# Attention feeding two MLPs: Phi's positive part on GpSimd, and a new order of the sums of x

## The diff under test

- GpSimd forms Phi's positive part as q + relu(-q) (phi_line) instead of ScalarE's second Relu (positive_q). ScalarE's exponential, which overwrites relu(-q), now waits for phi_line.
- TensorE turns the row factors (R) behind the first values of both heads, no longer between them, and ScalarE rounds R behind both passes of exp_rows(., 3, .).
- ScalarE copies the first rows' low half (low_first) ahead of the main part's (low_rows).
- VectorE's sum_x runs once per head, in two places, behind sum_first and a maximum; x_summed counts two per pair.

```diff
--- before.py
+++ after.py
@@ -386,7 +386,7 @@
             def store_x(p):
                 at = x_all_at(p)
                 x = x_all[:, at:at + S]
-                pool.wait_ge(x_summed, p + 1)
+                pool.wait_ge(x_summed, 2 * p + 2)
                 pool.wait_ge(q0_summed, p + 1)
                 pool.wait_ge(r_loaded[p % 2], 64 * (p // 2 + 1))
                 pool.tensor_tensor(x, x, r_rows[:, p % 2, :], ALU.mult).then_inc(x_stored, 1)
@@ -424,6 +424,14 @@
                 ph = phi[:, u].rearrange("p t (a d) -> p (t a) d", a=2)
                 pool.tensor_tensor(ph, ph, f_nat[:, u, :].rearrange("p (x o) -> p x o", o=1).to_broadcast([P, 2 * QT, D]), ALU.mult).then_inc(phi_scaled, 1)
 
+            def phi_line(p):
+                u = p % 2
+                pool.wait_ge(q_negated, p + 1)
+                if p >= 2:
+                    pool.wait_ge(turned[TAIL], p - 1)
+                q = nat[:, u, QT * P:2 * QT * P].rearrange("p (t c) -> p t c", t=QT)
+                pool.tensor_tensor(phi[:, u], q, phi_exp[:, :, :], ALU.add).then_inc(phi_line_done, 1)
+
             def phi_sum(p):
                 u = p % 2
                 pool.wait_ge(phi_line_done, p + 1)
@@ -434,6 +442,7 @@
             pool.tensor_scalar(qk[:, 0, EDGE:QCOLS], qk[:, 0, EDGE:QCOLS], -0.125, 1.0, ALU.mult, ALU.mult).then_inc(first_scaled, 1)
             pool.wait_ge(qk_loaded[0], 16)
             pool.tensor_scalar(qk[:, 0, 0:EDGE], qk[:, 0, 0:EDGE], -0.125, 1.0, ALU.mult, ALU.mult).then_inc(q_scaled, 1)
+            phi_line(0)
             for g in range(1, PAIRS + 2):
                 if is_pair(g - 1) and g >= 2:
                     scale_q(g - 1)
@@ -449,6 +458,8 @@
                     lo_weights((g - 9) // 2, 1)
                 if is_pair(g - 2):
                     phi_by_z(g - 2)
+                if is_pair(g - 1) and g >= 2:
+                    phi_line(g - 1)
                 if is_pair(g - 1):
                     round_vm(g - 1)
                 if is_pair(g - 2):
@@ -550,9 +561,11 @@
                     pe.wait_ge(low_done[C00], p + 1)
                     pe.wait_ge(vm_split, p + 1)
                     if p >= 1:
-                        pe.wait_ge(x_summed, p)
+                        pe.wait_ge(x_summed, 2 * p - 1)
                 else:
                     pe.wait_ge(low_done[C01], p + 1)
+                    if p >= 1:
+                        pe.wait_ge(x_summed, 2 * p)
                 for part, pt in enumerate((pt_hi, pt_lo)):
                     mm = pe.matmul(ps[:, x_at(a):x_at(a) + S - P], v_tile(u, a, 0), blocks(pt, a, 0, P, S), start=(part == 0), stop=False)
                 mm.then_inc(pv_done[0], 1)
@@ -646,8 +659,8 @@
                     scores(g - 1, 2)
                 if is_pair(g - 2):
                     first_values(g - 2, 0)
+                    first_values(g - 2, 1)
                     turn(g - 2, R)
-                    first_values(g - 2, 1)
                     turn(g - 2, C11)
                     turn(g - 2, C2)
                 if is_pair(g - 1):
@@ -795,15 +808,8 @@
                 q = nat[:, u, QT * P:2 * QT * P].rearrange("p (t c) -> p t c", t=QT)
                 act.activation(phi_exp[:, :, :], q, ACT.Relu, scale=-1.0).then_inc(q_negated, 1)
 
-            def positive_q(p):
-                u = p % 2
-                if p >= 2:
-                    act.wait_ge(turned[TAIL], p - 1)
-                q = nat[:, u, QT * P:2 * QT * P].rearrange("p (t c) -> p t c", t=QT)
-                act.activation(phi[:, u], q, ACT.Relu).then_inc(phi_line_done, 1)
-
             def exp_q(p):
-                act.wait_ge(q_negated, p + 1)
+                act.wait_ge(phi_line_done, p + 1)
                 act.activation(phi_exp[:, :, :], phi_exp[:, :, :], ACT.Exp, scale=-1.0).then_inc(phi_exp_done, 1)
 
             def x_round(c, phase):
@@ -858,17 +864,14 @@
             gate_exponents()
             exp_last(0)
             negative_q(0)
-            positive_q(0)
             exp_q(0)
             for g in range(2, PAIRS + 2):
                 if is_pair(g - 3):
                     exp_rows(g - 3, 0, 1)
                     round_chunk(g - 3, G)
                 if is_pair(g - 4):
+                    low_first(g - 4)
                     low_rows(g - 4)
-                    low_first(g - 4)
-                if is_pair(g - 2) and g > 2:
-                    positive_q(g - 2)
                 if is_pair(g - 2) and g > 2:
                     exp_q(g - 2)
                 if is_pair(g - 3):
@@ -880,11 +883,9 @@
                     round_chunk(g - 3, C10)
                 if is_pair(g - 2):
                     exp_rows(g - 2, 3, 0)
+                    exp_rows(g - 2, 3, 1)
                 if is_pair(g - 3):
                     round_chunk(g - 3, R)
-                if is_pair(g - 2):
-                    exp_rows(g - 2, 3, 1)
-                if is_pair(g - 3):
                     round_chunk(g - 3, C11)
                     round_chunk(g - 3, C2)
                 if is_pair(g - 2):
@@ -910,8 +911,8 @@
             last = PAIRS - 1
             exp_rows(last, 0, 1)
             round_chunk(last, G)
+            low_first(last - 1)
             low_rows(last - 1)
-            low_first(last - 1)
             round_chunk(last, C00)
             round_chunk(last, C01)
             round_chunk(last, C10)
@@ -1047,12 +1048,10 @@
                 dve.wait_ge(stat_step, 2 * p + 2)
                 dve.reciprocal(inv[:, u, :], den[:, u, :]).then_inc(inv_done, 1)
 
-            def sum_x(p):
+            def sum_x(p, a):
                 at = x_all_at(p)
                 dve.wait_ge(x_low_done, p + 1)
-                for a in range(2):
-                    add = dve.tensor_tensor(x_all[D * a:D * a + D, at + P:at + S], ps[0:D, x_at(a):x_at(a) + S - P], x_low[D:P, a, P:S], ALU.add)
-                add.then_inc(x_summed, 1)
+                dve.tensor_tensor(x_all[D * a:D * a + D, at + P:at + S], ps[0:D, x_at(a):x_at(a) + S - P], x_low[D:P, a, P:S], ALU.add).then_inc(x_summed, 1)
 
             def sum_first(p):
                 at, q0 = x_all_at(p), ring_at(p + 1, Q0)
@@ -1101,14 +1100,18 @@
 
             gates()
             for g in range(2, PAIRS + 2):
+                if is_pair(g - 4):
+                    sum_first(g - 4)
                 if is_pair(g - 2):
                     max_rows(g - 2, 4)
                 if is_pair(g - 4):
-                    sum_first(g - 4)
+                    sum_x(g - 4, 0)
                 if is_pair(g - 3):
                     split_chunk(g - 3, C00)
                 if is_pair(g - 2):
                     max_rows(g - 2, 3)
+                if is_pair(g - 4):
+                    sum_x(g - 4, 1)
                 if is_pair(g - 3):
                     split_chunk(g - 3, C01)
                     split_chunk(g - 3, C10)
@@ -1128,11 +1131,11 @@
                     norms(g - 2)
                     row_stats(g - 2)
                     split_chunk(g - 2, G)
-                if is_pair(g - 3):
-                    sum_x(g - 3)
 
             last = PAIRS - 1
             sum_first(last - 1)
+            sum_x(last - 1, 0)
+            sum_x(last - 1, 1)
             dve.sem_inc(h_free, 4)
             dve.sem_inc(hidden_used, 2)
             split_chunk(last, C00)
@@ -1145,9 +1148,10 @@
             split_chunk(last, PHI)
             split_chunk(last, TAIL)
             activate(0, 0, 0)
-            sum_x(last)
+            sum_x(last, 0)
+            sum_x(last, 1)
             sum_first(last)
-            dve.wait_ge(x_summed, PAIRS)
+            dve.wait_ge(x_summed, 2 * PAIRS)
             dve.wait_ge(q0_summed, PAIRS)
             dve.sem_inc(y_free, KM)
             lo_weights(EARLY)
```

## The program it belongs to

```python
# q, k, v: (4, 8, 576, 64); M_prev: (4, 8, 64, 64); all fp32
scores = scale * q @ k.T, causal
a = softmax(scores)
local = a @ v
phi(q) = where(q > 0, q, exp(q) - 1) + 1
mem_out = (phi(q) @ M_prev) / (phi(q) . z_prev + 1e-6)
x = g * mem_out + (1 - g) * local        # g = sigmoid(beta), per head
x = elu(x @ w_in) @ w_out                # 2304 tokens, 512 -> 2048 -> 512
out = (h * clip(h + 3, 0, 6) / 6) @ w_out2,  h = x @ w_in2
```

## The kernel as it stood

| | before |
|---|---|
| time, median of 3 runs (lowest, highest) | 1027.25 us (1025.92, 1027.73) |
| time of the profiled execution | 1028.52 us |
| its span | 1026.7 us |
| one middle pair, from one sum_x to the next | 14.07 us |
| busy from 120 to 160 us of the span (40 us): PE | 39.08 us |
| the same: ACT (ScalarE) | 37.16 us |
| the same: DVE (VectorE) | 33.84 us |
| the same: POOL (GpSimd) | 32.23 us |
| granted TensorE clock, 0 to 40 us, then 40 to 400 us | 0.87, then 1.00 |

### Profiler output for the unedited kernel

The page is one execution under the profiler, slowest core; times in us unless marked ns, Lnnn a source line. Parts: engine busy times, 40 slices in busy tenths (PEclk is TensorE's granted clock), DMA queues, the critical chain, the costliest instruction groups (busy, mean ns, idle before and its releaser), DMA issues.

```text
span 1026.7 us, 13936 instructions
## 1 busy us (share of the span) xinstructions
PE 1010.9 (98%) x5184; PEld 818.8 (80%) x5184; DVE 630.0 (61%) x1170; ACT 320.1 (31%) x744; POOL 173.6 (17%) x255
## 2 busy tenths in 40 slices
PE   6999999999999999999999999999999999999998
PEld 3776666678888888888998888888888888888897
DVE  4888888888664344434455566755655655555565
ACT  5999999985222101201212223001000100100000
POOL 6577878770000000000000000000000000000000
PEclk8999999999999999999999999999999999999999
DMA  5344344312330000000000232000000100100010
GB/s 185 125 155 134 130 144 154 115 44 74 103 103 1 1 1 1 0 0 0 1 1 1 63 102 82 21 1 25 17 0 0 41 0 0 41 0 0 0 42 21
DMA packets 22162, 49.50 MB, mean 48 GB/s; under 512 B 5200, under 2 KB 5344, under 8 KB 22112
## 3 DMA queue, kind: packets, MB, share of 16 engines
q1 hardware_dynamic: 21968, 48.84, 14.4%
q10 hardware_dynamic: 144, 0.00, 0.0%
HBM read 44.04 MB, written 4.79 MB: 48 GB/s over the span
## 4 chain that ended last, share of the span: by engine, by line
PE 85%; ACT 7%; DVE 5%; POOL 1%; issue 1%; DMA 0%; POOLq 0%; DVEq 0%; ACTq 0%
PE ps L601 38%; PE ps L615 19%; PE ps L623 19%; ACT prob L748 3%; PE ps L486 2%; DVE x_all L1054 2%; PE ps L525 1%; PE ps L557 1%; ACT x_low L754 1%; PE ps L531 1%; DVE pt_lo L1021 1%; DVE neg_max L1007 1%; ACT phi_exp L796 1%; PE ps L489 1%; DVE x_all L1061 1%
## 5 line engine op out<-in xcount | busy, mean ns | idle before, releaser
L601 PE MATMUL ps<-x_hi,w 128*128 128x512 f32 (+1 forms) x1280 | 362.7, 368 | 0.0
L601 PEld LDWEIGHTS ps<-x_hi,w 128*128 128x128 f32 x1280 | 232.8, 188 | 40.8
L601 PE MATMUL ps<-x_lo,w 128*128 128x512 f32 (+1 forms) x640 | 235.4, 368 | 0.0
L615 PE MATMUL ps<-h_hi,w 128*128 128x512 f32 (+1 forms) x640 | 181.2, 368 | 0.0
L623 PE MATMUL ps<-w,h_hi 128*128 128x512 f32 x576 | 177.7, 390 | 0.0
L601 PEld LDWEIGHTS ps<-x_lo,w 128*128 128x128 f32 x640 | 120.7, 189 | 20.1
L615 PEld LDWEIGHTS ps<-h_hi,w 128*128 128x128 f32 x640 | 116.1, 189 | 19.9
L1098 DVE CAST h_hi<-act_tmp 128x512 fp32r<-128x512 f32 (+1 forms) x160 | 64.0, 400 | 110.5 <-PE ps L615 58.6
L843 ACT ACTIVATE act_tmp<-ps 128x512 f32<-128x512 f32 (+1 forms) x80 | 44.4, 556 | 276.8 <-PE ps L601 276.8
L623 PEld LDWEIGHTS ps<-w,h_hi 128*128 128x128 f32 x576 | 107.2, 188 | 21.5
L615 PE MATMUL ps<-h_lo,w 128*128 128x512 f32 (+1 forms) x320 | 117.7, 368 | 0.0
(11 more groups left out here) (122 smaller groups left out, 1152.8 us busy)
## 6 DMA issues: line engine op xcount, KB each, us to landing
nat<-nat_in SPq DMA_DIRECT2D x16, 768.0 KB, 4.4
qk<-qk_t SPq DMA_DIRECT2D x15, 608.0 KB, 4.4
stage<-w_in SPq DMA_DIRECT2D x32, 256.0 KB, 2.7
stage<-w_out SPq DMA_DIRECT2D x32, 256.0 KB, 3.0
out<-rows_out SPq DMA_DIRECT2D x18, 256.0 KB, 2.1
r_rows<-r_dram SPq DMA_DIRECT2D x32, 128.0 KB, 2.7
r_rows<-r_dram SPq DMA_DIRECT2D x32, 16.0 KB, 2.6
qk<-qk_t SPq DMA_DIRECT2D x1, 352.0 KB, 5.0
```

The source lines that it names most:

```text
L601: mm = pe.matmul(ps[:, bank:bank + width], w[:, n, wp, 0, cols], xp[:, m, 0:width], start=(m == 0 and part == 0), stop=(m == KM - 1 and pa ...
L615: mm = pe.matmul(ps[:, Y_AT + 512 * m:Y_AT + 512 * m + width], w[:, n, wp, 1, cols], hp[:, n % 2, 0:width], start=(n == 0 and part == 0), ...
```

## Forecast, written ahead of the run

A 14.07 us loop through ScalarE, VectorE and TensorE was taken to bound the pairs. Gaining 0.07 us over 14 pairs (1.0 us) and losing 1.0 to 1.1 us at the start about cancelled: 1027.0 us, range 1023.8 to 1029.8.

## Timing with the edit

Run time went up by 0.99%.

| | before | changed |
|---|---|---|
| median | 1025.94 us | 1036.82 us |
| lowest to highest of 5 runs | 1025.76 to 1027.73 | 1036.46 to 1037.78 |
| ratio, with its 95% interval | | 1.0099 (1.0088 to 1.0110) |
| time and span of the profiled execution | 1028.52, 1026.7 us | 1036.82, 1035.0 us |
| busy from 120 to 160 us: PE, ACT, DVE, POOL | 39.08, 37.16, 33.84, 32.23 us | 38.20, 35.46, 33.67, 37.15 us |

The changed kernel is 1.0% slower, and the spans of the two profiled executions differ by 8.3 us. ScalarE and TensorE do less in the same 40 us, although nobody took work from TensorE. So the pairs have become longer, and not by more work.

A forecast was written before the change was run, and what follows sets the result against it.

The forecast's parts named there:

- The pair of the kernel before: Middle pairs: a loop through ScalarE's low_rows, VectorE's sums and splits and TensorE's turns, said to repeat every 14.07 us.
- low_first ahead of low_rows costs nothing: ScalarE in the middle pairs: low_first's input ends at 130.92, low_rows could start at 130.55; VectorE's first sum stays near 131.4.
- The same list of operations, about 5.4 us: VectorE after its first sum: unchanged list, some 0.1 us wait for C00, C10 split near 137.0, C01 slipping to about 136.5.
- C00 split 0.5 us earlier: VectorE in the middle pairs: the split of C00 was to come about 0.5 us earlier.
- Phi on GpSimd: Middle pairs: ScalarE loses a 0.72 us pass, most of its 0.6 us hidden; GpSimd's 1.55 us pass fits its 2.51 us wait.
- The 1.0 us at the start: Pair 0: ScalarE's exponential waits for GpSimd's pass, about 1.53 us instead of 0.72; with hand-overs 1.0 to 1.1 us later.
- the only other way that it worked out: TensorE gains 0.25 us a pair from C00's early split, 3.5 us in all: 1024.8 us; faster by over 0.2% had 0.30.

## Afterwards

### Why the prediction was wrong

The forecast was 1027.0 us, no change, with 1023.8 to 1029.8 us as its range. Measured were 1036.82 us, 1.0% over the kernel before.

The main cause is the place of low_first, ScalarE's copy of the first rows' low half, ahead of low_rows. It makes ScalarE wait in every pair for the first rows, TensorE's last work of the pair, before it begins low_rows. This move alone (with VectorE's sum_first moved along) made the kernel before 0.67% slower, with 14.27 us a pair instead of 13.79 us. As the last of the four parts, on top of the other three, it took the pair from 14.09 to 14.36 us and the kernel from 1032.14 to 1036.82 us. Point by point:

**The pair of the kernel before.** The forecast took 14.07 us for every middle pair, from one stretch of the trace. Only the six pairs in which ScalarE also rounds half a weight tile, about 0.51 us, take 14.07 us. Nearly all others take 13.56 us: mean 13.79. In the changed kernel every pair takes 14.36 us, with the weight pass or without. So the kernel before was bound by a loop that ran through ScalarE, and the change put another loop, without ScalarE's long stretch, above it. This reading alone hid about half of the loss: against 14.07 us the growth would be 0.29 us a pair, against the real mean it is 0.57.

**The step that failed most: low_first ahead of low_rows costs nothing.** The forecast let low_first wait for the end of the first rows at 130.92 us, 0.37 us behind the point at which low_rows could start, and concluded that "VectorE's first sum therefore starts near 131.4, as before". The step from the first rows' end to that sum was right (0.45 us in the changed trace, to 134.71 us). Two things were not. The 0.37 us came from a pair with the weight pass; in the pairs without it the first rows end 0.89 us behind the start of low_rows, and there the copy waited 0.96 us when it alone was moved. And the forecast kept the end of the first rows itself where it was. Once ScalarE copies the first rows' low half first, everything behind it hangs on TensorE's last work of the pair: ScalarE idles 0.43 us for it, and does both copies before the exponential and the rounding of C00. A loop has closed: 5.89 us from the first rows' end to the second head's first values (134.26 to 140.15 us), and 8.48 us on TensorE alone from there to the next first rows' end (C2's short wait for R, below, is in it). Their sum is the pair, 14.37 us. This order alone, put into the kernel before, made pairs of 14.27 us and cost 0.67% (1034.10 against 1026.88 us). Taken out of the changed kernel it brought the ratio to the kernel before from 1.0099 to 1.0050 (1032.14 us). And with TensorE doing the first rows ahead of the products with M, so that the copy runs beside those products and every other order stays, the ratio fell to 1.0051 (1032.99 us) and the pair to 14.10 us. It is the largest single cause.

**"The same list of operations, about 5.4 us", with the second head's sum ahead of C01.** The forecast saw that C01 comes behind the second sum and set its end at 136.5 us, 5.6 us behind the first rows. It ended 5.84 us behind them (139.40 + 0.70 = 140.10, against 134.26). VectorE waits 0.27 us for C00's rounding, where 0.1 was forecast, and the sum cannot start until the maximum ahead of it has fully ended: 1.24 us from start to start (137.51 to 138.75) where the maximum was followed by a split 1.13 us later in the kernel before (134.66 to 135.79). In the kernel before alone, summing head by head made a pair without weight pass 0.44 us longer and cost 0.56% (1032.40 us); with both sums left side by side and only counted apart it cost nothing (1027.32 against 1027.22 us). How much of this is in the changed kernel depends on its company: with Phi's positive part already off ScalarE, the same step took the pair only from 13.82 to 13.91 us and the kernel from 1027.81 to 1028.80 us. The gain that the forecast set against it, C00 split 0.5 us earlier, was of the right kind but led nowhere, since the next wait, for C01, took its place: with both sums back ahead of C00 the changed kernel took 1036.93 us, the same, and TensorE waited 0.83 us for C00 instead of 0.42 us for C01.

The Trainium skill, page "VectorE: DVE Perf Modes", section "Two Vector instructions with no wait between them", says that a Vector instruction whose output or inputs start in another group of 32 partitions than the last ones did starts only when all earlier ones have finished. The second head's sum writes SBUF from partition 64 on and reads its SBUF input from partition 64 on; the instructions ahead of it read and write SBUF from partition 0. The trace agrees: 1.24 us from the maximum's start to the sum's, against 1.13 us from the same maximum to a split.

**The turn of R.** The forecast named no wait for it. Two banks go round, so C2's turn needs R's bank rounded; with R moved to just ahead of C11, C2 waits 0.27 us for ScalarE. Put back, it gave 0.18 us a pair (1034.64 us, ratio 1.0070), and it cost as much when it was added to Phi's part and the sum head by head (13.91 to 14.09 us a pair). Alone in the kernel before it cost 0.06 us a pair: C2 waited the same 0.27 us, but C3's turn behind it was 0.18 us shorter. In the changed kernel it is the second cause.

**Phi on GpSimd.** Here the forecast was right for the kernel before: ScalarE's 0.62 us stood beside VectorE's list, and taking them away left the pairs at 13.55 and 14.07 us. In the changed order they would stand on the chain: with the pass back on ScalarE the kernel took 1044.49 us. GpSimd's pass fitted into its wait, as forecast. The 1.0 us at the start was right too: with pair 0 left on ScalarE the changed kernel took 1035.86 us, 0.96 less.

So the 1.0% comes from the new order around x's low halves and sums, low_first's place above all, which lets every pair wait for TensorE's last rows and then for VectorE's longer way to C01: 14.36 in place of 13.79 us a pair, 7.9 us over 14 pairs, and 1 us at the start. The shares depend on the order in which the parts are put in. Alone, low_first's place, the sum head by head, R and Phi's part cost 6.6, 5.2, 0.8 and 0.3 us over those pairs, 12.9 us in all. Put in one after the other, Phi's part, the sum, R and low_first's place cost 0.3, 1.3, 2.5 and 3.8 us, which is the 7.9. The forecast gave a slower kernel a chance of 0.25, but the only other way that it worked out was a faster one; it had no path by which the pairs could grow.

The Trainium skill, page "Perfetto Trace Analysis", section "Identifying the Most-Contended Engine", says to optimize the engine with the highest occupancy first. By this case's trace ScalarE was the busiest beside TensorE (37.16 of 40 us). For the kernel before the runs do not bear it out: less work on ScalarE alone brought no gain (1028.20 against 1026.88 us, the difference lying at the start), and in the changed kernel ScalarE is less busy (35.46 of 40 us) and the pairs are longer. In the changed order, where ScalarE's pass would stand on the chain, taking it off did pay (1044.49 to 1036.82 us).

### What to carry to other kernels

In a software pipeline over several engines, measure the period of every iteration before costing anything: two values (13.56 and 14.07 us here) with one small operation between them tell which engine the loop runs through. Then cost a reordering round the whole loop, back to the same point one iteration later, and not from one fixed moment: an operation moved ahead of another also inherits its input's time, and that input is set by the iteration itself. A wait that is hidden behind other work stays free only as long as nothing urgent is queued behind it on the same engine.

### What the hardware showed that I had not expected

- How far two ScalarE instructions overlap differs from one couple to the next. In the changed kernel low_rows starts 0.28 us after low_first, which lasts 0.38 us, so they overlap by 0.10 us. Phi's exponential starts 0.93 us after low_rows, which lasts 0.90, and the rounding of C00 0.76 us after that exponential, which lasts 0.74: no overlap. In the kernel before positive_q and the exponential lie 0.64 us apart at 0.74 us each (131.76 and 132.40 us). The two couples without overlap read different memories one after the other (PSUM and SBUF), but that is not the reason by itself: in the kernel before the Relu of 0.75 us at 126.47 us reads SBUF, and the rounding from PSUM behind it starts 0.63 us later. What decides it is not shown.
- TensorE's granted clock is 0.67 from 10 to 20 us and 0.81 from 20 to 30 us in the kernel before's trace, 0.77 and 0.89 in the changed one's (means over both of its levels), and 1.00 in both from 30 us on, behind stretches in which TensorE was busy 3.68 and 3.63 of the first 10 us. The lower level, 0.50 of full speed (1.2 against 2.4 GHz), is granted from 14 to 23 us in the kernel before's profiled execution, with 1.00 from 24 us on, but only from 16 to 21 us in that of the kernel with the sums changed alone, with 1.00 from 22 us on. The first low_rows started at 33.09 us in that profiled execution of the kernel before, and at 31.84 and 31.64 us in those of the kernels with R or the sums changed alone, whose starts do nearly the same work. What follows the last low_rows takes 786.2 to 786.3 us in all three. So over 1 us of the difference between two single executions can come from the start, and the longer stretch at the lower clock is the likely reason; no run shows it alone.
